# Two first-layer products placed in the last steps of attention, idle matmuls between the first tiles

### What does this kernel compute?

```python
attn = softmax(where(mask, scale * q @ k.T, -1e9))      # batch 4, 8 heads, 576 tokens, 64
x = (attn @ v)  as (4, 576, 512)
u = x + (x.T @ U @ V).T                                 # rank 32, along the tokens
x = u + relu(u @ w1) @ w2                               # 512 -> 2048 -> 512
u = x + real(fft(fft(x, axis=1), axis=2))
out = u + relu(layernorm(u) @ w1b) @ w2b
```

### What does the change do?

In the last batch's main steps 2 and 8 the first two weight pieces are split, and in steps 3 to 6 the four chunks of the first token group; these stood in the drain before. The 24 matmuls of `hidden(0)` and `hidden(1)` are issued in eight chunks between the drain's steps. The two buffers of the split tokens change places in memory, since the first group's is now written while queries and keys are still read. After the first four scores on TensorE stand 4, 4, 3 and 2 matmuls on a zero tile.

```diff
@@ ScalarE
             for b in range(BATCH):
                 for n in range(NQ):
                     act_step(n, b, True, b > 0)
+                    if b == BATCH - 1 and n in (2, 8):
+                        weight_high(n // 8)
+                    if b == BATCH - 1 and 3 <= n < 3 + CT:
+                        split_high(0, n - 3)
             for n in range(5):
                 act_step(n, BATCH, False, True)
-                if n == 1:
-                    act.wait_ge(s_scores, NQ * BATCH)
-                    weight_high(0)
-                if n == 2:
-                    split_high(0, 0)
-                    split_high(0, 1)
-                if n == 3:
-                    split_high(0, 2)
-                    split_high(0, 3)
-            weight_high(1)
+            act.wait_ge(s_scores, NQ * BATCH)
             weight_high(2)
@@ VectorE
-            for n in range(6):
-                if n < 5:
-                    dve_step(n, BATCH, False, True)
-                else:
-                    mix_split(BATCH - 1, 1)
-                if n == 2:
-                    weight_low(0)
...
-            weight_low(1)
+            for b in range(BATCH):
+                for n in range(NQ):
+                    dve_step(n, b, True, b > 0)
+                    if b == 0 and n == NQ - 1:
+                        mix_constants()
+                    if b == BATCH - 1 and n in (2, 8):
+                        weight_low(n // 8)
+                    if b == BATCH - 1 and 3 <= n < 3 + CT:
+                        split_low(0, n - 3)
+            for n in range(5):
+                dve_step(n, BATCH, False, True)
+            mix_split(BATCH - 1, 1)
             weight_low(2)
@@ TensorE
+            def keep_warm(count):
+                for _ in range(count):
+                    mm(bank[6][:, :], warm[:, 0:P], warm[:], start=True, stop=True)
...
                 for n in range(NQ):
                     pe_step(n, b, True, b > 0)
-            for n in range(5):
-                pe_step(n, BATCH, False, True)
...
+                    if b == 0 and n < 4:
+                        keep_warm((4, 4, 3, 2)[n])
...
+            early = [(0, c) for c in range(CT)] + [(1, c) for c in range(CT)]
+            for n in range(5):
+                pe_step(n, BATCH, False, True)
+                for s, c in early[n and 2 * n - 1:2 * n + 1]:
+                    hidden_chunk(s, c)
             pe.wait_ge(s_xt_sb, NQ * BATCH)
-            hidden(0)
             for s in range(STEPS):
-                if s + 1 < STEPS:
+                if 1 < s + 1 < STEPS:
                     hidden(s + 1)
                 before_output(s)
                 output(s)
```

More of the change, by code:

```diff
@@ L135, in program @@
         uh, ul = zip(*[(core.take(f"uh{i}", [P, CT, GT], f32r), core.take(f"ul{i}", [P, CT, GT], f32r))
-                       for i in range(2)])
+                       for i in (1, 0)][::-1])
         hh_at = core.at
@@ L774, in dve_step @@
                     add_u(b - 1, n - 1)
[L776 to L780, removed]
             def split_low(group, c):
@@ L1124, in pe_step @@
                     project(b, 0, range(4, NL))
+            def keep_warm(count):
+                for _ in range(count):
+                    mm(bank[6][:, :], warm[:, 0:P], warm[:], start=True, stop=True)
             pe.wait_ge(s_warm, 1)
-            for _ in range(WARM):
-                mm(bank[0], warm[:, 0:P], warm[:], start=True, stop=True)
+            keep_warm(WARM)
             pe.wait_ge(s_prep, 4)
@@ L1133, in _, with hidden_chunk, hidden @@
                     pe_step(n, b, True, b > 0)
-            for n in range(5):
-                pe_step(n, BATCH, False, True)
-            def hidden(s):
+                    if b == 0 and n < 4:
+                        keep_warm((4, 4, 3, 2)[n])
+            def hidden_chunk(s, c):
                 group, f = s // FP, s % FP
                 q, i = group // NG, group % 2
-                if group % NG == 0:
+                if c == 0 and group % NG == 0:
                     pe.wait_ge(s_wsplit, PP * q + PIECES.index((0, f)) + 1)
-                if s >= 2:
+                if c == 0 and s >= 2:
                     pe.wait_ge(s_hl, s - 1)
+                if c == 0 and s < 2:
+                    pe.wait_ge(s_masked, NQ * BATCH)
                 dst = hid_bank[s % 2][:, 0:GT]
-                for c in range(CT):
[L1147 to L1152, removed]
+                if f == 0:
+                    pe.wait_ge(s_ul, CT * group + c + 1)
+                mm(dst, w1h[:, f, c, :], uh[i][:, c, :], start=(c == 0), stop=False)
+                mm(dst, w1h[:, f, c, :], ul[i][:, c, :], start=False, stop=False)
+                ins = mm(dst, w1l[:, f, c, :], uh[i][:, c, :], start=False, stop=(c == CT - 1))
+                if c == CT - 1:
+                    ins.then_inc(s_hid, 1)
+            def hidden(s):
+                for c in range(CT):
+                    hidden_chunk(s, c)
             def output(s):
```

### What did one profiled run look like?

One profiled execution on the slowest core, in us unless ns is written; L12 is line 12 of the kernel. 1 busy time (PEld: TensorE's weight loads), 2 busy tenths in 40 slices (PEclk: granted clock), 3 DMA queues, 4 the chain that ended last, 5 costly groups with the idle time before them and its releaser, 6 DMA issues. The chain is left out here.

```text
span 1001.3 us, 14639 instructions
## 1 busy us (share of the span) xinstructions
PE 986.4 (99%) x5648; PEld 885.7 (88%) x5648; DVE 424.3 (42%) x1204; ACT 303.3 (30%) x724; POOL 69.1 (7%) x96
## 2 busy tenths in 40 slices
PE   8999899999999999999999899999999999999998
PEld 6888789999999999999999799999999999999997
DVE  5877753122214423455738736544123522221221
ACT  7777632211223312121424412313112411111110
POOL 0000000000000000203303303220000000000000
PEclk9999999999999999999999999999999999999999
DMA  9950032022125512412606613332232422202200
GB/s 265 284 149 2 12 116 80 1 79 79 55 67 179 162 37 87 142 50 92 208 26 205 226 37 113 114 127 74 86 137 95 146 76 95 95 15 80 95 32 32
DMA packets 67222, 101.41 MB, mean 101 GB/s; under 512 B 27185, under 2 KB 34737, under 8 KB 67154
## 3 DMA queue, kind: packets, MB, share of 16 engines
q1 hardware_dynamic: 63666, 90.77, 28.2%
q0 software_dynamic: 3200, 9.45, 3.2%
q10 hardware_dynamic: 288, 0.26, 0.1%
HBM read 67.43 MB, written 33.03 MB: 100 GB/s over the span
## 5 line engine op out<-in xcount | busy, mean ns | idle before, releaser
L793 DVE SCALAR_TENSOR_TENSOR hl<-pair_bank,hh 128x384 fp32r<-128x384 f32 x192 | 106.9, 557 | 518.5 <-ACT hh L539 518.4
L539 ACT ACTIVATE hh<-pair_bank 128x384 fp32r<-128x384 f32 x192 | 94.3, 491 | 629.8 <-PE pair_bank L1151 629.8
L1149 PE MATMUL pair_bank<-uh,w1h 128*128 128x384 f32 x768 | 259.5, 338 | 1.4 <-DVE ul L788 1.4
L1151 PE MATMUL pair_bank<-uh,w1l 128*128 128x384 f32 x768 | 259.0, 337 | 0.0
L1150 PE MATMUL pair_bank<-ul,w1h 128*128 128x384 f32 x768 | 257.9, 336 | 0.0
L1167 PE MATMUL pair_bank<-w2h,hl 128*128 128x512 f32 x384 | 152.1, 396 | 0.0
L1149 PEld LDWEIGHTS pair_bank<-uh,w1h 128*128 128x128 f32 x768 | 144.3, 188 | 8.7 <-DVE ul L788 1.7
L1165 PE MATMUL pair_bank<-w2h,hh 128*128 128x512 f32 x384 | 151.5, 395 | 0.0
L1166 PE MATMUL pair_bank<-w2l,hh 128*128 128x512 f32 x384 | 151.4, 394 | 0.0
L1150 PEld LDWEIGHTS pair_bank<-ul,w1h 128*128 128x128 f32 x768 | 144.3, 188 | 6.8
L1151 PEld LDWEIGHTS pair_bank<-uh,w1l 128*128 128x128 f32 x768 | 144.1, 188 | 0.0
(11 more groups left out here) (110 smaller groups left out, 971.3 us busy)
## 6 DMA issues: line engine op xcount, KB each, us to landing
wraw<-w SPq DMA_DIRECT2D x64, 256.0 KB, 3.0
half<-res SPq DMA_DIRECT2D x36, 256.0 KB, 2.1
res<-half SPq DMA_DIRECT2D x12, 768.0 KB, 5.8
u_in<-un_t SPq DMA_DIRECT2D x12, 768.0 KB, 4.7
u_t<-acts SPq DMA_DIRECT2D x4, 1152.0 KB, 5.1
u_in<-u_t SPq DMA_DIRECT2D x6, 768.0 KB, 5.5
mixed<-res SPq DMA_DIRECT2D x18, 256.0 KB, 2.5
x<-mixed POOLq DMA_DIRECT2D x24, 192.0 KB, 5.2
```

The costliest lines, as they stand in the source:

```text
L539: nc.scalar.activation(hh[:, s % 2, :], hid_bank[s % 2][:, 0:GT], ACT.Relu).then_inc(s_hh, 1)
L793: nc.vector.scalar_tensor_tensor(hl[:, s % 2, :], hid_bank[s % 2][:, 0:GT], 0.0, hh[:, s % 2, :].bitcast(f32), ALU.max, ALU.subtract).then ...
L1149: mm(dst, w1h[:, f, c, :], uh[i][:, c, :], start=(c == 0), stop=False)
L1151: ins = mm(dst, w1l[:, f, c, :], uh[i][:, c, :], start=False, stop=(c == CT - 1))
```

### How long did it take before?

| what | value |
|---|---|
| median of 3 runs | 1005.7 us (1004.21 to 1016.66) |
| profiled execution, its time / its span | 1003.1 us / 1001.3 us |
| TensorE (PE) busy, of the span | 986.4 us, 99% |
| VectorE (DVE) / ScalarE (ACT) busy | 424.3 us, 42% / 303.3 us, 30% |
| 0 to 10 us: PE busy, granted PE clock | 7.04 us, 1.00 |
| 100 to 110 us: PE / DVE / ACT busy, clock | 9.93 / 9.10 / 7.50 us, 1.00 |
| 110 to 120 us: PE / DVE / ACT busy, clock | 9.27 / 5.33 / 5.50 us, 1.00 |
| 120 to 130 us: PE / DVE / ACT busy, clock | 8.03 / 6.18 / 4.93 us, 0.66 |

### Faster or slower?

Change in run time: +1.6%.

| kernel | median | runs | ratio to the kernel before, 95% interval |
|---|---|---|---|
| before | 1006.92 us (1004.21 to 1016.66) | 6 | |
| with the change | 1024.74 us (1016.72 to 1026.36) | 6 | 1.0155 (1.0113 to 1.0197) |

The kernel became slower by about 1.5% by the ratio; the medians lie 17.8 us apart. The profiled execution has a span of 1022.7 us, 21.4 us more than before: the profiled execution of the kernel before, 1003.1 us, was faster than each of its six timed runs.

What follows compares the result with a forecast made beforehand. Bound by one chain through in-order ScalarE and VectorE in attention's last batch: +10 us delay, -5.5 drain, +0.3 idle matmuls, sum +5, plus 0.5 for the clock; from 1004.5 to 1010 us, range 1002 to 1017.

Steps and rivals of the forecast that it cites:

- Direction and chain: Last batch of attention: mask, exponents, cast and subtraction become one chain in six steps, VectorE waiting about 2.0 us a step.
- the clock term: Attention's last batch: stalls leave TensorE idle nearly half of some 20 us; up to 4 us may come on top, 0.5 added.
- The chain's delay: Last batch: six waits give 12 us, some 2 us fall where VectorE waited for the projection anyway; last mask about 10 us later.
- The drain: End of attention: hidden products fill the gaps and keep the clock, the output then waits about 2 us; 5.5 us saved.
- The projection of ten matmuls: Before the first output product: 3.70 us at half clock before, 1.85 us once the products keep the clock.
- The wait for mix split, weight subtraction and relu: Before the output: about 2 us of waiting for these, which the hidden products used to cover.
- The idle matmuls at the start: After the first scores: cost 0.3 us, because the clock there was already full.

### Why was the prediction wrong?

The main cause of the loss: in six steps of the last batch VectorE's subtraction stood behind the cast that ScalarE makes at the end of the same step, and the next norm and mask stood behind the subtraction. VectorE waited 10.9 us there, TensorE waited for VectorE, and its clock fell to 0.50. With nothing changed but the place of the subtractions, one step later, the kernel took 1003.26 us instead of 1024.74 us. With the order kept and idle matmuls in the waits it took 1014.55 us: the delay cost about 10 us, the half clock another 10.

- **Direction and chain were right.** The prediction said that mask, exponents, cast and subtraction become one chain and that VectorE waits about 2.0 us a step. The waits were 1.3 to 2.5 us, six of them.
- **The step that failed is the size of the clock term.** The prediction put it as "up to 4 us may come on top; I add 0.5". It measured about 10 us: the changed kernel reached its first transposition of the group's sums, a mark that all these kernels have behind attention, at 166.1 us, the one with the idle matmuls in the waits at 155.5 us. The prediction expected stalls of nearly half of some 20 us; in the kernel before, gaps of 0.55, 0.18 and 0.66 us in the drain had already come before half clock, with TensorE busy for 4.61 of the 6 us up to 122 us. Its last 2 us, and the next 2:

```profile
120.00:122.00 2.00, 1.34 (x12) 1.16 (x11) 1.77 (x5) 1.02 (x2) 0.00 (x0) 0.73 0.02 4
122.00:124.00 2.00, 1.45 (x7) 0.76 (x5) 1.65 (x6) 1.31 (x3) 0.00 (x0) 0.50 0.42 119
```

- **Where the half clock cost time.** It cost nothing where VectorE's wait set the pace: two steps mostly at 0.50 took 4.27 and 4.09 us from mask to mask, and 4.28 and 4.11 us at full clock. It cost 6.1 us in the other main steps, where TensorE itself became the limit: the two local projections in steps 9 and 10, 1.89 and 1.03 us before, took 3.62 and 1.91 us, and the last mask waited 3.60 us for scores behind the first of them, where it waited 1.49 us before. Another 2.6 us fell in the drain and about 1.5 us between the first output product and the first transposition. The changed kernel's six runs go with the clock too: 1016.72 us at a mean granted clock of 0.990, 1026.36 us at 0.978.
- **The chain's delay came out at its forecast, in part by luck.** It was put at 10 us up to the last mask: six waits of 2.0 us, of which 2 us would be covered by a projection. With the clock kept by idle matmuls, the last mask came 125.88 - 116.05 = 9.8 us later with the waits than without them. But the waits add up to 10.6 us, not 12, and little was covered: with only the two weight subtractions left behind their casts, TensorE waited 2.06 us for the second, just before a projection. The prediction had no term for the added work, which delayed the last mask by 2.6 us even without the waits, 1.0 us of it from before the last batch.
- **The drain gave less.** Forecast as 5.5 us saved. From the last mask to the first output product it took 19.42 us before and 15.65 us with full clock, 3.8 us less, and 1.2 us less in the changed kernel, whose clock was at half until 137 us. With the subtractions one step later and the products put back behind the drain it took 19.8 us, and the kernel 1006.23 us. The projection of ten matmuls, taken as 1.85 us (half of its time before), took 2.35 us at full clock. The wait for mix split, weight subtraction and relu, which the prediction named, is there: 0.53 and 0.85 us of idle TensorE before the first output product.
- **The idle matmuls at the start** were forecast at 0.3 us. In the changed kernel the last batch began 1.35 us later than before, but the first keys had also landed later (the first scores at 6.89 instead of 5.68 us). Beyond the delay of the first scores, 0.1 to 0.3 us remain in the four kernels compared; no run took the idle matmuls out alone.
- **The sum**, up to the first transposition: the waits were forecast at 10 us and cost 9.9, the clock at 0.5 and cost 10.6 (0.35 us of it a later start), and the rest was to give back 5.2 us and gave 1.1. The base of 1004.5 us lay 2.4 us under the median measured with the result. The range (1002 to 1017 us) had room for the chain, but not for the clock: the kernel with the idle matmuls in the waits, 1014.55 us, lies in it.

Of the 21.4 us between the two profiled spans, 19.4 are explained up to the first transposition. The last 2.0 us arise later, at least in part in the second mixing: TensorE waits there for VectorE twice, 1.43 and 1.70 us in the kernel before and 1.48 and 1.67 us in the changed one, and of these two only in the changed one did the clock fall behind them (0.50 from 592 to 595 us). It fell there in the kernel with the subtractions later too (0.91 over 20 us), which took 1.4 us more than the one before from that transposition to the end and was not slower as a whole. Whether these 2.0 us are a cost of the change stays open.

The Trainium skill ("TensorE: Matmul & The Clock Gate", section "Architectural detail: the array is 16× 32×32, not 1× 128×128") states that ScalarE's and VectorE's queues are strictly first in, first out; the trace agrees: norm and mask stood with their inputs ready behind a subtraction that waited 1.94 us.

### What carries over to other kernels?

When work is slipped into steps of an in-order pipeline, ask for each piece what stands behind it in the same queue: a consumer in the same step as its producer on another engine ties the two queues together, and one step of distance cost nothing here, where the operand wasn't needed yet. Price an idle gap of TensorE not by its own length alone but with the stretch at half clock that may follow it, and check in which steps the work at half clock becomes the limit itself: in the others the half clock was free here. A kernel with idle matmuls in the gaps parts the two shares.

### What did the runs show of the hardware?

- In the kernel with only the two weight subtractions left behind their casts, one wait of 2.19 us, after continuous work at clock 1.00, was followed by a stretch at 0.50 from about 98.8 to 105.6 us; the ten-matmul projection in it took 3.48 us instead of 2.35. The two levels, 0.50 and 1.00 of full speed, are 1.2 and 2.4 GHz. The Trainium skill ("TensorE: Matmul & The Clock Gate", section "What's actually happening") gives these two states for trn2, and the trace agrees: in the stretches of 2 us the clock stood at 0.50 or 1.00, with other values only where it changed.
- Waits of the same length did not always have the same effect. In that same execution another wait, of 2.06 us, left the clock at 1.00 (from 120 to 124 us). Before the first output product TensorE waited 0.53 and 0.85 us both in the changed kernel and in the one with the subtractions later. In the first the clock then fell (0.83 between 150 and 160 us, and the output matmuls took 0.63 us instead of 0.39); in the second it stayed at 1.00. What decides it these runs don't show.
- With idle matmuls on a zero tile, 8 in each of five waits of about 2 us and 6 before the first output product, the clock stayed at 1.00 in every stretch of 10 us up to 170 us, with TensorE still waiting 0.3 to 0.5 us behind four of them.
